# The first block of a linear-attention and MLP kernel: its four tiles reordered across the engines

## What was changed

Ahead of step 0 the issue order of the four tiles changes on every engine: scans of later tiles come ahead of the rounding of earlier ones, keys and queries of tiles 0 and 3 are scaled on VectorE and those of 1 and 2 on GpSimd, tiles 1 and 3 put their masked scores into `h_gate` in place of `masked_t`, 29 products with the unit matrix are issued on TensorE in three places, and the sums of squares of tiles 0 to 2 move in between the first tiles' copies. Those of later tiles start one step ahead of their scores in place of two. The loads are reordered, decays and keys ahead of values.

```diff
--- before.py
+++ after.py
@@ -47,6 +47,9 @@
 SCORE_AT = (2, 5, 8, 11)
 DECAYS_LEAD = 3
 SCALE_LEAD = 2
+CHECK_LEAD = 1
+
+WARM_UP = (16, 8, 5)
 
 
 W_ORDER = [(kind, g) for g in range(NGRP) for kind in ("in", "out")]
@@ -166,6 +169,10 @@
 
         def banks(t):
             return o_ps if t in (1, 3) else att_ps
+
+        def masked_of(t):
+
+            return h_gate[:, :, :].rearrange("p a (b c) -> p a b c", b=PAIRS) if t in (1, 3) else masked_t[:, :, :, :]
 
         def bank_user_before(t):
             return t - 1 if t > 4 else t - 2
@@ -289,12 +296,20 @@
                         sp.dma_start(x_parts[place, n % 2, :, m, c * TILE:(c + 1) * TILE].bitcast(F32),
                                      tails[rows, t % 2, :, :].bitcast(F32)).then_inc(tails_moved[t % 2], 16)
 
-            for t in range(BATCH):
-                load_decays(t)
-                load_keys(t)
-                load_values(t)
-                if t >= 2:
-                    load_w(t - 2)
+            load_decays(0)
+            load_keys(0)
+            load_decays(1)
+            load_keys(1)
+            load_values(0)
+            load_decays(2)
+            load_keys(2)
+            load_values(1)
+            load_w(0)
+            load_decays(3)
+            load_keys(3)
+            load_values(2)
+            load_w(1)
+            load_values(3)
             load_decays(4)
             load_keys(4)
             load_values(4)
@@ -350,8 +365,10 @@
                 nc.gpsimd.tensor_tensor(w_slot(n, W_LO), w_slot(n, W_RAW), w_slot(n, W_HI).bitcast(F32),
                                         ALU.subtract).then_inc(w_lo_split, 1)
 
-            for t in range(BATCH):
+            for t in (1, 2):
+                pool.wait_ge(to_token_made, t + 1)
                 scale(t)
+            pool.wait_ge(q_scaled, BATCH)
             split_w(0)
             split_w(1)
             for g in range(2 * STEPS):
@@ -433,12 +450,23 @@
             act.wait_ge(init_vec, 1)
             nc.scalar.activation(squares[:, 0:1], ones[:, :], ACT.Copy).then_inc(act_warm, 1)
             act.wait_ge(act_warm, 1)
-            for t in range(BATCH):
-                copy_keys(t)
-                x_high(t)
-                first_state(t)
-                if t in (1, 2):
-                    split_w(t - 1)
+            copy_keys(0)
+            check_ranges(0)
+            x_high(0)
+            first_state(0)
+            copy_keys(1)
+            check_ranges(1)
+            x_high(1)
+            split_w(0)
+            first_state(1)
+            copy_keys(2)
+            check_ranges(2)
+            split_w(1)
+            x_high(2)
+            copy_keys(3)
+            first_state(2)
+            x_high(3)
+            first_state(3)
             for g in range(2 * STEPS + LAG):
                 n, f = divmod(g, FT)
                 if g < 2 * STEPS:
@@ -447,9 +475,8 @@
                 if g >= FT and f == LAG - 1:
                     evacuate(n - 1)
                 if g == 0:
-                    for t in range(BATCH):
-                        check_ranges(t)
-                for t in tiles_at(g, -SCALE_LEAD):
+                    check_ranges(BATCH - 1)
+                for t in tiles_at(g, -CHECK_LEAD):
                     check_ranges(t)
                 for t in tiles_at(g, 0):
                     if t < TILES - BATCH:
@@ -481,6 +508,14 @@
                 nc.vector.tensor_tensor_scan(to_token(t), to_token(t), seeds[:, :], 0.0, ALU.mult,
                                              ALU.max).then_inc(to_token_made, 1)
 
+            def scale(t):
+                wait_loaded(dve, kq_loaded, t)
+                past(dve, k_scaled, t)
+                nc.vector.tensor_tensor(keys(t), keys(t), revs(from_end(t))[:, :, 0:TILE], ALU.mult).then_inc(k_scaled, 1)
+                dve.wait_ge(to_token_made, t + 1)
+                past(dve, q_scaled, t)
+                nc.vector.tensor_tensor(queries(t), queries(t), revs(to_token(t))[:, :, 0:TILE], ALU.mult).then_inc(q_scaled, 1)
+
             def decay_state(t):
                 past(dve, y_made, t if t > BATCH else 0)
                 dve.wait_ge(from_end_made, t + 1)
@@ -495,8 +530,8 @@
             def mask(t):
                 for half in range(2):
                     dve.wait_ge(scored, 2 * t + half + 1)
-                    past(dve, y_made, t)
-                    nc.vector.tensor_tensor(masked_t[:, half, :, :], pairs(banks(t)[half][:, :]),
+                    past(dve, y_made, t if t >= BATCH else t - 1)
+                    nc.vector.tensor_tensor(masked_of(t)[:, half, :, :], pairs(banks(t)[half][:, :]),
                                             causal[:, :].unsqueeze(1).broadcast_to([P, PAIRS, TILE]), ALU.mult).then_inc(masked, 1)
 
             def x_low(t):
@@ -570,12 +605,19 @@
             dve.wait_ge(init_pool, 4)
 
             make_decays(0)
+            scale(0)
             make_decays(1)
-            for t in range(BATCH):
-                mask(t)
-                x_low(t)
-                if t + 2 < BATCH:
-                    make_decays(t + 2)
+            mask(0)
+            make_decays(2)
+            x_low(0)
+            mask(1)
+            make_decays(3)
+            x_low(1)
+            scale(3)
+            mask(2)
+            mask(3)
+            x_low(2)
+            x_low(3)
             for g in range(2 * STEPS + LAG):
                 n, f = divmod(g, FT)
                 if g < 2 * STEPS:
@@ -605,6 +647,10 @@
 
         @block.tensor
         def _(pe):
+            def warm_up(i):
+                for _ in range(WARM_UP[i]):
+                    nc.tensor.matmul(h_ps[0][:, 0:P], ident[:, :], ident[:, :], start=True, stop=True)
+
             def score(t):
                 bank_even, bank_odd, _ = banks(t)
                 before = bank_user_before(t)
@@ -638,7 +684,7 @@
                     for kind, j in enumerate((m, TAIL)):
                         for half in range(2):
                             last = nc.tensor.matmul(bank_y[HALF * half:HALF * (half + 1), m * TILE:(m + 1) * TILE],
-                                                    first_values(t)[:, kind, m, half, :], masked_t[:, half, j, :],
+                                                    first_values(t)[:, kind, m, half, :], masked_of(t)[:, half, j, :],
                                                     start=kind == 0, stop=kind == 1)
                 last.then_inc(y_made, 1)
 
@@ -652,7 +698,7 @@
                     for half in range(2):
                         h = 2 * j + half
                         last = nc.tensor.matmul(bank_y[half_rows(half), cols], values(t)[:, h * HD:(h + 1) * HD],
-                                                masked_t[:, half, j, :], start=True, stop=False)
+                                                masked_of(t)[:, half, j, :], start=True, stop=False)
                     for half in range(2):
                         last = nc.tensor.matmul(bank_y[half_rows(half), cols], decayed[:, half, j, :], queries(t)[:, j, :],
                                                 start=False, stop=True)
@@ -734,11 +780,25 @@
 
             pe.wait_ge(init_pool, 4)
             pe.wait_ge(init_vec, 1)
-            for t in range(BATCH):
-                score(t)
-                turn_keys(t)
-                attend_first(t)
-                add_up(t)
+            warm_up(0)
+            score(0)
+            turn_keys(0)
+            warm_up(1)
+            attend_first(0)
+            add_up(0)
+            score(1)
+            turn_keys(1)
+            warm_up(2)
+            attend_first(1)
+            add_up(1)
+            score(2)
+            turn_keys(2)
+            score(3)
+            attend_first(2)
+            add_up(2)
+            turn_keys(3)
+            attend_first(3)
+            add_up(3)
             for g in range(2 * STEPS + LAG):
                 if g < 2 * STEPS:
                     hidden(g)
```

## The program it belongs to

```python
def _attn_ref(q, k, v, alpha):            # B, H, S, D = 4, 8, 768, 48
    state = np.zeros((B, H, D, D))
    for t in range(S):
        state = alpha[:, :, t, :, None] * state + einsum('bhd,bhe->bhde', k[:, :, t], v[:, :, t])
        y[:, :, t] = einsum('bhd,bhde->bhe', q[:, :, t], state)
    return y

x = attn_out.transpose(0, 2, 1, 3).reshape(3072, 384)
h = x @ w_in                              # 384 -> 2048
x = (h * clip(h + 3, 0, 6) / 6) @ w_out   # 2048 -> 384
h = x @ w_in2
return (maximum(h, 0) ** 2) @ w_out2
```

## The kernel as it stood

| | |
|---|---|
| time | 921.34 us (921.05 to 922.92, 3 runs) |
| profiled execution | 921.02 us, span 919.3 us |
| TensorE (PE) busy | 888.9 us, 97% of the span |
| PE busy in 0 to 40 us | 8.34 of 10 us in 10:20, 6.72 of 10 in 20:30, 6.43 of 10 in 30:40 |
| PE busy in 50 to 55 us | 1.69 of 5 us |
| PE busy in 100 to 919 us | 814.0 of 819 us |
| VectorE (DVE), ScalarE (ACT), GpSimd (POOL) busy | 330.3, 337.8, 316.8 us |

### Its profile

One profiled execution on the slowest core, in us unless ns is written; L12 is line 12 of the kernel. 1 busy time (PEld: TensorE's weight loads), 2 busy tenths in 40 slices (PEclk: granted clock), 3 DMA queues, 4 the chain that ended last, 5 costly groups with the idle time before them and its releaser, 6 DMA issues.

```text
span 919.3 us, 12632 instructions
## 1 busy us (share of the span) xinstructions
PE 888.9 (97%) x4978; PEld 734.6 (80%) x4978; DVE 330.3 (36%) x494; ACT 337.8 (37%) x600; POOL 316.8 (34%) x250
## 2 busy tenths in 40 slices
PE   3879999999999999999999999999999999999997
PEld 3758888888888888888888888888888888888886
DVE  5457536525453553544123331121221221211211
ACT  1464433424333342343344542333333332332332
POOL 3453333424433433343233333323333233233332
PEclk9789999999999999999999999999999999999999
DMA  9803212220412222130013200000000000000000
GB/s 296 306 20 88 54 53 56 78 70 14 107 54 54 54 55 60 47 96 17 5 69 104 82 22 1 34 1 1 35 1 0 35 1 1 35 0 1 35 1 34
DMA packets 22361, 47.68 MB, mean 52 GB/s; under 512 B 3616, under 2 KB 10016, under 8 KB 22304
## 3 DMA queue, kind: packets, MB, share of 16 engines
q1 hardware_dynamic: 22304, 46.89, 17.2%
HBM read 40.19 MB, written 4.72 MB: 49 GB/s over the span
## 4 chain that ended last, share of the span: by engine, by line
PE 94%; DVE 2%; ACT 1%; issue 1%; DMA 1%; SPq 0%; DVEq 0%; ACTq 0%
PE h_ps L699 43%; PE o_ps L712 42%; PE att_ps L619 2%; PE att_ps L654 2%; PE att_ps L657 2%; PE att_ps L630 1%; DMA x_mid<-att_in 1%; PE att_ps L673 1%; DVE masked_t L499 1%; PE att_ps L640 1%; PE o_ps L640 0%; DVE x_mid L476 0%; ACT squares L367 0%; ACT squares L371 0%; DVE x_mid L481 0%
## 5 line engine op out<-in xcount | busy, mean ns | idle before, releaser
L345 POOL TENSOR_TENSOR g_parts<-h_act,g_parts 128x512 fp32r<-128x512 f32 x192 | 251.9, 1312 | 571.3 <-ACT g_parts L409 571.3
L712 PE MATMUL o_ps<-g_parts,w_out_hi 128*128 128x512 f32 x1152 | 327.2, 389 | 0.0
L699 PE MATMUL h_ps<-x_parts,w_in_hi 128*128 128x512 f32 x1152 | 298.7, 395 | 4.0 <-DVE h_act L526 3.8
L699 PEld LDWEIGHTS h_ps<-x_parts,w_in_hi 128*128 128x128 f32 x1152 | 213.8, 189 | 49.1 <-DVE h_act L526 4.0
L712 PEld LDWEIGHTS o_ps<-g_parts,w_out_hi 128*128 128x128 f32 x1152 | 216.5, 188 | 45.1
L409 ACT ACTIVATE g_parts<-h_act 128x512 fp32r<-128x512 f32 x192 | 121.3, 632 | 292.7 <-PE o_ps L712 262.8
L529 DVE SCALAR_TENSOR_TENSOR h_act<-h_ps,h_gate 128x512 f32<-128x512 f32 x96 | 66.3, 691 | 290.5 <-ACT h_gate L404 290.5
L712 PE MATMUL o_ps<-g_parts,w_out_lo 128*128 128x512 f32 x576 | 165.6, 389 | 0.0
L699 PE MATMUL h_ps<-x_parts,w_in_lo 128*128 128x512 f32 x576 | 162.4, 390 | 0.0
L526 DVE SCALAR_TENSOR_TENSOR h_act<-h_gate,h_ps 128x512 f32<-128x512 f32 x96 | 65.7, 684 | 181.5 <-ACT h_gate L401 181.4
L699 PEld LDWEIGHTS h_ps<-x_parts,w_in_lo 128*128 128x128 f32 x576 | 108.6, 188 | 22.9
(11 more groups left out here) (85 smaller groups left out, 407.4 us busy)
## 6 DMA issues: line engine op xcount, KB each, us to landing
inputs<-att_in SPq DMA_DIRECT2D x20, 451.5 KB, 4.4
inputs<-att_in SPq DMA_DIRECT2D x20, 448.0 KB, 5.6
w_in_raw<-w_in SPq DMA_DIRECT2D x8, 768.0 KB, 9.4
w_out_raw<-w_out SPq DMA_DIRECT2D x8, 768.0 KB, 10.6
result<-inputs SPq DMA_DIRECT2D x18, 256.0 KB, 2.3
inputs<-v_in SPq DMA_DIRECT2D x20, 192.0 KB, 5.6
x_parts<-tails SPq DMA_DIRECT2D x120, 16.0 KB, 2.9
x_mid<-att_in SPq DMA_DIRECT2D x4, 451.5 KB, 8.4
```

Of the source, the lines that this page charges most:

```text
L345: nc.gpsimd.tensor_tensor(g_parts[:, g % 2, 1, :], h_act[:, g % 2, :], g_parts[:, g % 2, 0, :].bitcast(F32), ALU.subtract).then_inc(g_lo, 1)
L699: last = nc.tensor.matmul(h_ps[g % 2][:, :], w[:, m, cols], x_parts[:, n % 2, part, m, :], start=m == 0 and i == 0, stop=m == KT - 1 and i ...
L712: return nc.tensor.matmul(o_ps[m][:, :], w[:, f, m * P:(m + 1) * P], g_parts[:, g % 2, part, :], start=f == 0 and w is w_out_hi and part = ...
```

## Timing with the edit

Run time went down by 1.2%.

| | before | after |
|---|---|---|
| median | 921.24 us (921.05 to 922.92, 4 runs) | 910.6 us (908.91 to 911.25, 4 runs) |
| profiled execution, its span | 921.02 us, 919.3 us | 911.25 us, 909.5 us |
| step 0 starts | 40.99 us | 32.67 us |
| step 3 starts behind step 0 | 14.97 us | 10.93 us |
| step 4 starts behind step 0 | 25.29 us | 22.31 us |

The ratio of the times is 0.9878, 95% interval 0.986 to 0.9896: 10.6 us faster. The two traces differ by 9.8 us of span, and the table splits that: 8.3 us ahead of step 0, 3.0 us more up to step 4 (22.31 against 25.29), and 1.5 us lost again behind it.

The account below looks back on a forecast made before the run. Once the steps run, TensorE was taken to bound the kernel; ahead of step 0, VectorE becomes the chain. From 921.3 us, 10.5 us ahead of step 0 and 5 us for the stall were subtracted: 906 us, range 902 to 911.5.

Parts of the forecast that it names:

- products that stay slow ahead of step 0: Fallback case ahead of step 0: TensorE's products stay slow, step 0 starts near 36 us, kernel takes about 911 us.
- The head: Stretch ahead of step 0: the four first tiles overlap, step 0 starts near 30.5 us in place of 40.99, 10.5 us gained.
- its condition: Ahead of step 0: the gain needs TensorE's faster products, value products at 1.53 us a set; unit products fill waits for this.
- 4 us of extras on VectorE: VectorE ahead of step 0: 4 us for reciprocals, roundings, loads not yet there and GpSimd beside a scan.
- VectorE as the chain: Ahead of step 0: VectorE's scans 9.8 us, masks 5.0, scaling 2.5 and 4 more, from 4.9 us, end near 26.3 us.
- the last two sets of products: TensorE just ahead of step 0: two sets of value products at 1.53 us and what lies between and behind add 4 us.
- The stall in step 3: TensorE's 3.81 us wait for ScalarE's second gate and most of the slow stretch go, 5 us gained.
- tile 4's masks still hold TensorE a little: Behind the removed stall: a small remaining wait of TensorE for tile 4's masks, given no size, within the 5 us gain.

## Review

### Why the prediction was right, and where its sum was not

The forecast was 906 us in a range of 902 to 911.5; 910.6 us was measured. Direction and range hold, the size doesn't: 15.5 us of gain were forecast, 10.6 us came, and the time lies 0.9 us inside the upper end of the range. It also lies beside the 911 us that the prediction gave for products that stay slow ahead of step 0. That is chance: step 0 was to start near 36 us there, and started at 32.67 us.

**The main cause of the gain is the order of the first four tiles.** With nothing but that order put into the kernel before (old loads, all scaling on GpSimd, one buffer, no unit products, old sums of squares) it took 912.3 us against 920.96, 8.7 us of the 10.6. The sums of squares alone gave 2.1 us (919.04 against 921.11). The other parts are each about as large as the scatter of the runs: undoing the scaling on VectorE cost 1.0 us, undoing the loads 0.6 us, undoing the unit products gained 2.0 us, and undoing the second buffer (in a kernel without unit products) gained 0.8 us. The sums of squares alone are shown by their interval (ratio 0.9969 to 0.9991); none of the last four is clear of the scatter. -8.7 - 2.1 - 1.0 - 0.6 + 2.0 + 0.8 is -9.6 us, beside the measured -10.6.

**The head: step 0 was forecast at 30.5 us and started at 32.67 us.** The prediction named its condition, TensorE at the faster of its two levels, and took the 29 unit products (products with the unit matrix, which only keep TensorE busy) to fill the waits to that end. This is the step that failed. In the trace TensorE ran at full speed until 22 us, idled 2.1 us for tile 3's keys and queries, where no unit products are, and then ran at a granted clock of 0.50 until 30.8 us: 2.83 us for tile 2's value products and 2.08 us for tile 3's scores, in place of 1.53 and 1.16. Without any unit product step 0 started at 29.14 us and the kernel took 908.57 us. With 16 more in that idle time, put into a kernel that also has masks ahead of scans and the later sums two steps ahead, the level stayed up, but they took 3.75 us and the time stayed where it was (903.08 us against 902.95).

Part of that idle time is a load. The prediction counted loads that aren't there yet among 4 us of extras on VectorE, and in the trace VectorE idled 1.27 us for tile 3's decays. Four traces of kernels with this head had 0, 1.07, 1.27 and 2.27 us of that wait, 1.42, 1.89, 2.10 and 3.10 us of idle time of TensorE, and step 0 at 30.41, 31.08, 32.67 and 33.50 us, in this order. So how late the load lands sets where in these 3 us the head ends; the level fell in all four, also without the wait. Why the load lands at different times isn't shown.

**VectorE as the chain: about right, but only one of two.** The forecast had its work ahead of the last two sets of products end at 26.3 us; in the trace tile 3's masks ran from 26.13 to 27.4 us. They stood behind TensorE's slow scores, though, and VectorE had idled 0.99 us for them. With the scaling of tiles 0 and 3 taken off VectorE, the kernel was not faster (911.62 us), though TensorE also ran tile 0's scores at half speed in that trace.

**The stall in step 3: 5 us forecast, 3.0 us up to step 4, and 1.5 us lost later.** The mechanism was right: with fewer sums ahead of ScalarE's second gate the wait of 3.81 us and the slow products behind it are gone, and step 3 starts 10.93 us behind step 0 in place of 14.97. Mis-sized is the rest, "tile 4's masks still hold TensorE a little". They held it 1.62 us before the change and hold it 3.12 us now, and its level falls again behind that. VectorE runs tile 5's scans, 1.23 and 1.93 us, ahead of tile 4's masks, and one step before spends 3.90 us on the low part of a weight group that takes 1.75 us elsewhere (this part was not tested by a run, and it is still there, 3.92 us, in the kernel in which the wait is gone). With the scans of tile 5 alone moved back, tile 4's wait was gone and an equal one, 3.10 us, stood at tile 5. With masks ahead of scans in every step, and the sums two steps ahead, both were gone and the kernel took 902.95 us.

**Not foreseen: the sums one step ahead cost 1.5 us later on.** The prediction gave this part of the change no price. A sum in the step before a tile's masks delays ScalarE's gate there, and so VectorE's masks: ahead of tile 5 the gate starts 7.8 us behind the start of step 4, and 6.5 us with the sums two steps ahead and step 4's slow start taken off. From step 4 to the end the kernel took 853.0 us before the change and 854.5 us behind it; with the sums of tiles 5 and on put back to two steps ahead it was 853.7 us, 0.9 us of it because step 4 began at half speed in that trace.

The three shortfalls of the traces are 2.2 us in the head, 2.0 us up to step 4 and 1.5 us behind it, 5.7 us: the forecast gain of 15.5 less these is 9.8 us, the difference of the two spans (919.3 and 909.5 us).

The best version of this study took 902.0 us (ratio 0.9796, interval 0.9782 to 0.9809): the change without its unit products, with masks ahead of scans in each step, and the sums of later tiles two steps ahead.

### What to carry to other kernels

When a stall is removed, look at what the waiting engine needs next and when that becomes ready: here the wait of 3.81 us went, the next one grew from 1.62 to 3.12 us, and with that one mended a wait of 3.10 us stood a tile later, until the order on VectorE itself was mended (what TensorE waits for first, work for later tiles behind it). Filler products on TensorE are no gain by themselves: 29 of them in early waits gained nothing (908.57 us without them, 910.6 us with them), and 16 in the last wait ahead of dense work held the level up but took longer than the wait. Whether fewer, sized to that wait, would pay was not run. When a change has many parts, run the largest alone on the old kernel; one edit of order carried 8.7 of 10.6 us here.

### What the runs showed of the hardware

**TensorE's level falls behind short waits, and not always behind the same one.** Kernels with the same head fell behind 1.42, 1.89, 2.10 and 3.10 us of idle time ahead of tile 3's scores, each time to a granted clock of 0.50, while the kernel with the new order alone idled 1.48 us at the same place and stayed at 1.00. Step 0 of that one head started at 30.41, 31.08, 32.67 and 33.50 us in four traces. These times go with VectorE's wait for the load of tile 3's decays, 0, 1.07, 1.27 and 2.27 us. Which idle time lowers the level isn't settled by these runs. With 16 products in it the level stayed up in the one trace taken, and five runs lay within 0.21 us of each other. The Trainium skill, page "TensorE: Matmul & The Clock Gate", section "Why this matters for your kernels", asks to leave no long idle gaps between bursts of matmuls, to avoid drops in the middle of a kernel. The traces agree with the direction of that advice, but the falls here stand behind gaps of 1.42 and 2.10 us, shorter than the one that the page names, and the measurement decides.

**VectorE beside GpSimd.** The low part of a weight group took VectorE 3.90 us while GpSimd ran two products beside it, and 1.76 us without them. The timeline of GpSimd in the kernel after:

```profile
40.85 1.18 POOL L356 TENSOR_TENSOR inputs<-inputs 112x512 f32<-112x512 f32 x1
42.00 1.27 POOL L360 TENSOR_TENSOR g_parts<-h_act,g_parts 128x512 fp32r<-128x512 f32 x1
```

and VectorE's next weight group, with GpSimd idle:

```profile
56.78 1.76 DVE L579 TENSOR_TENSOR w_out_lo<-w_out_raw,w_out_hi 128x1536 fp32r<-128x1536 f32 x1
```

The excess, 2.14 us, is near the time of the two GpSimd products that lies inside the 3.90 us (to 43.27 from 40.98, 2.29 us). The masks, whose first input is in PSUM, took 1.26 to 1.29 us a pair with GpSimd busy or not. The Trainium skill, page "SBUF — State Buffer", section "Who interferes with whom", says that a VectorE instruction with two SBUF inputs contends with a GpSimd instruction that reads SBUF, and that the port pair which they share is an exclusive lock. This trace agrees, by the 2.14 us beside the 2.29. The prediction allowed for this beside a scan (2.16 us against 1.23), and not in the steps.
